# Other ticks for the attention phases beside the first unit of an MLP

### Which function is being tuned?

```python
scores = where(block_i >= block_j, q @ k.T / 8, -1e9)
attn = softmax(scores) @ v                       # (4, 8, 576, 64)
x = attn as (2304, 512)
h = x @ w_in                                     # 512 -> 2048
g = where(h >= 1, h, where(h <= -1, 0, (h + 1) ** 2 / 4))
x = g @ w_out                                    # 2048 -> 512
logits = x @ phi                                 # 32 slots
slot_input = softmax(logits, over tokens).T @ x
slot_out[e] = relu(slot_input[e] @ w1[e]) @ w2[e]
out = softmax(logits, over slots) @ slot_out
```

### What does the change do?

SC is the tick in which the scores of a phase are computed, `turn_at` the tick of VectorE's transposes of prob, and PV the tick of the products with v. Ticks count from M0 = 7, where the MLP starts. Before, phases 4 to 11 had their scores at ticks 4, 8, ... 32, and the other 36 every 121/35 = 3.46 ticks from tick 36. After, phases 4 to 7 have them at ticks 4, 11, 18 and 25, and the other 40 every 124/39 = 3.18 ticks from tick 33. The last phase has its scores at tick 157 in both. For phases 4 to 7 the turn comes 6 ticks behind the scores instead of 5, and the products with v 8 instead of 7. All tables that hang on these (loads of q, k and v, the side work of a unit) move with them; the work itself is the same.

```diff
         for a in range(PHASES):
             k = a - PRO_PHASES
-            SC.append(a if k < 0 else M0 - 3 + (4 * k if k < 8 else 32 + (k - 8) * 121 // 35))
+            SC.append(a if k < 0 else M0 - 3 + 7 * k if k < 4 else M0 + 26 + (k - 4) * 124 // 39)
         early = lambda a: a < PRO_PHASES
         scores_at = {SC[a]: a for a in range(PHASES)}
         sums_at = {SC[a] + (1 if early(a) else 3): a for a in range(PHASES)}
-        turn_at = {SC[a] + (2 if early(a) else 5): a for a in range(PHASES)}
-        PV = [SC[a] + (3 if early(a) else 7) for a in range(PHASES)]
+        turn_at = {SC[a] + (2 if early(a) else 6 if a < 8 else 5): a for a in range(PHASES)}
+        PV = [SC[a] + (3 if early(a) else 8 if a < 8 else 7) for a in range(PHASES)]
         pv_at = {PV[a]: a for a in range(PHASES)}
```

### What did one profiled run look like?

The page is one execution under the profiler, slowest core; times in us unless marked ns, Lnnn a source line. Parts: engine busy times, 40 slices in busy tenths (PEclk is TensorE's granted clock), DMA queues, the critical chain, the costliest instruction groups (busy, mean ns, idle before and its releaser), DMA issues.

```text
span 662.0 us, 20178 instructions
## 1 busy us (share of the span) xinstructions
PE 606.5 (92%) x8173; PEld 488.5 (74%) x8173; DVE 438.8 (66%) x1288; ACT 275.7 (42%) x913; POOL 170.7 (26%) x385
## 2 busy tenths in 40 slices
PE   2477889999999999999999999999999999999973
PEld 2366778788888888787878878788888988984321
DVE  4848788878778887777676867777785444334223
ACT  5646645454544455333435433353442332230102
POOL 2676351633322333132121313212231000000000
PEclk9999989999999999999999999999999999998998
DMA  8774357695344692346562274642442799686958
GB/s 265 221 230 145 114 172 249 223 329 164 127 160 135 213 276 81 105 128 186 184 228 62 91 220 129 212 164 62 118 148 71 289 429 404 255 325 240 369 225 286
DMA packets 41196, 132.97 MB, mean 201 GB/s; under 512 B 5392, under 2 KB 11536, under 8 KB 39440
## 3 DMA queue, kind: packets, MB, share of 16 engines
q1 hardware_dynamic: 40352, 130.37, 57.6%
q10 hardware_dynamic: 752, 1.31, 0.6%
HBM read 118.55 MB, written 13.11 MB: 199 GB/s over the span
## 4 chain that ended last, share of the span: by engine, by line
PE 83%; DVE 5%; issue 3%; DMA 3%; POOL 2%; ACT 2%; SPq 1%; ACTq 0%; DVEq 0%
PE banks L666 11%; PE banks L644 11%; PE banks L646 10%; PE banks L645 10%; PE banks L667 10%; PE banks L668 10%; PE banks L620 8%; PE banks L600 7%; DMA w_sb<-w 2%; PE banks L737 2%; DVE own L973 1%; POOL prob L1211 1%; PE banks L683 1%; PE banks L724 1%; PE banks L694 1%
## 5 line engine op out<-in xcount | busy, mean ns | idle before, releaser
L1211 POOL TENSOR_SCALAR prob<-prob,inv 128x224 f32<-128x224 f32 (+8 forms) x264 | 128.4, 505 | 319.1 <-DVE inv L998 319.1
L644 PE MATMUL banks<-x_hi,w_hi 128*128 128x384 f32 x384 | 135.4, 353 | 2.9 <-POOL w_lo L1218 1.4
L646 PE MATMUL banks<-x_hi,w_lo 128*128 128x384 f32 x384 | 130.0, 339 | 0.0
L645 PE MATMUL banks<-x_lo,w_hi 128*128 128x384 f32 x384 | 129.6, 338 | 0.1
L1023 DVE SCALAR_TENSOR_TENSOR g_full<-g_a 128x384 f32<-128x384 f32 x96 | 55.6, 579 | 96.4 <-ACT g_a L886 96.1
L666 PE MATMUL banks<-w_hi,g_hi 128*128 128x512 f32 x288 | 117.8, 409 | 0.3 <-DVE y_tok L1048 0.2
L864 ACT ACTIVATE prob<-banks,shift 128x224 f32<-128x224 f32 (+8 forms) x264 | 102.0, 404 | 37.4 <-DVE shift L982 33.5
L886 ACT ACTIVATE g_a<-banks,small 128x384 f32<-128x384 f32 x96 | 55.8, 581 | 140.8 <-PE banks L646 140.8
L668 PE MATMUL banks<-w_hi,g_lo 128*128 128x512 f32 x288 | 114.2, 396 | 0.0
L667 PE MATMUL banks<-w_lo,g_hi 128*128 128x512 f32 x288 | 114.1, 396 | 0.0
L620 PEld LDWEIGHTS banks<-prob_t,v_sb 64*64 64x64 f32 x3328 | 60.0, 139 | 37.2 <-issue 37.1
(11 more groups left out here) (103 smaller groups left out, 615.1 us busy)
## 6 DMA issues: line engine op xcount, KB each, us to landing
w_lo<-w_scr SPq DMA_DIRECT2D x40, 512.0 KB, 3.3
w_hi<-w_scr SPq DMA_DIRECT2D x40, 512.0 KB, 4.8
w_sb<-w SPq DMA_DIRECT2D x7, 2048.0 KB, 12.3
qk_sb<-qk SPq DMA_DIRECT2D x32, 384.0 KB, 5.2
w_sb<-w SPq DMA_DIRECT2D x21, 512.0 KB, 9.1
v_sb<-v SPq DMA_DIRECT2D x48, 192.0 KB, 4.1
v_sb<-v SPq DMA_DIRECT2D x32, 288.0 KB, 4.4
w_raw<-w_mlp SPq DMA_DIRECT2D x16, 512.0 KB, 5.4
```

Source lines behind the costliest of these rows:

```text
L644: pe.matmul(o, wh, xh, start=(c == 0), stop=False)
L645: pe.matmul(o, wh, xl, start=False, stop=False)
L646: mm = pe.matmul(o, wl, xh, start=False, stop=(c == DC - 1))
L1211: pool.tensor_scalar(v_, v_, inv[:, s, hd, n:n + 1], 1.0, ALU.mult, ALU.mult).then_inc(s_norm, 1)
```

### What were the times without the change?

| | before |
| --- | --- |
| time, median of 3 (lowest to highest) | 662.42 us (659.96 to 663.64) |
| profiled execution: time, span | 663.3 us, 662.0 us |
| TensorE matmuls busy | 606.5 us (92%) |
| VectorE busy | 438.8 us (66%) |
| ScalarE busy | 275.7 us (42%) |
| GpSimd busy | 170.7 us (26%) |
| mean granted clock of TensorE | 0.991 |

### Did it help?

Slower: a run takes 5.1% more time than it did.

The changed kernel takes 696.78 us (median of 4, 691.04 to 700.0) beside 662.85 us for the kernel before: 1.0511 times as long, with a 95% interval of 1.0434 to 1.0587. It is 34 us slower, where 653.5 us was forecast.

What follows compares the result with a forecast made beforehand. It took TensorE to be held up before the products with v beside the first unit, with VectorE running late there: 662.4 - 10.3 - 1.8 + 3 = 653.3 us; predicted 653.5 us, range 648.5 to 659.5.

Steps and rivals of the forecast that it cites:

- VectorE has room: Beside the later units: forty phases stand 8% closer, where VectorE was said to have room; no time was charged for it.
- The strongest way to the other side: Closer forty phases make products with v wait 0.4 us each, 16 us in all, giving 666 us; slower by over 0.5%: 0.06.
- the 3 us that the forecast itself takes back: First unit: shorter ticks make ScalarE wait longer than 2.4 us for raw weights, delaying the gates; 3 us added.
- a gain of 1.8 us: Beside the first unit, 80 to 100 us: granted clock 0.91 right after a wait; another 1.8 us to be had.
- The 10.3 us of waits before the products: First unit, 45 to 135 us: TensorE idle before products with v; nearly all of 10.3 us should go.
- one link of that chain, the transposes: First unit: VectorE does a weight's low part and two gate instructions before prob's transposes, so products start after 2.37 us idle.
- the matrix work is only moved: Whole kernel: no matmul is taken away, so at most some 12 us are to be had.

### Why was the prediction wrong?

**The main cause.** The closer forty phases (3.18 ticks apart instead of 3.46) met a unit's side work: its share of the soft mixture, four groups of matmuls beside the next unit, each of which VectorE has to read out of its bank (a drain). Products with v and side work share banks 2 and 3, and the side work may only stand in a tick that neither holds products nor follows them. With phases mostly three ticks apart that is the tick right before the next products, and, since scores come seven ticks ahead of products and sums three behind scores, it is also a tick with the scores and maxima of one phase and the sums of another. VectorE does these first, so the shared bank came free late: 17.6 us of waits that name a drain beside units 1 to 4, where the kernel before had one such wait, of 1.6 us. With the same ticks, but all the side work done first within the tick, the kernel took 670.78 us (1.0148) instead of 696.78 us (1.0511); the same order in the kernel before changed nothing clear of noise (660.46 us, 0.9980, 0.9957 to 1.0002). So most of the loss is shown to come from that order in those ticks: about 24 us of the 34 (3.6 of 5.1 points) by these two kernels. That size is less sure than the cause, since two kernels with the same collisions, one with the first four phases put back, one with two of them a tick later, took 1.0348 and 1.0384, for a reason that stays open. That VectorE takes instructions strictly in order is also what "TensorE: Matmul & The Clock Gate" of the Trainium skill says in "Architectural detail"; the trace agrees, with a drain that started 3.6 us after its matmul, behind maxima and sums that took the time between.

**"VectorE has room" beside units 1 to 4: the step that failed.** The prediction read the room from the busy share, 30.21 of 40 us, and took nothing for the closer phases. A share says that the queue has gaps, not that the instruction which frees a bank stands in front. VectorE's share of units 1 to 4 even fell (296.3 of 419.0 us after 283.7 of 380.5, 71% after 75%), and the place of its drains in the queue cost 17.6 us of waits.

**The strongest way to the other side** was put as 0.4 us for each of forty products, 16 us, and 666 us; with the 3 us that the forecast itself takes back it comes to 669. The waits did stand before the products, but at nine of them, up to 3.4 us each, and for banks; the sum was close (16 us against 17.6), by luck more than by its working, and the price of the clock was missing.

**The clock** was counted only as a gain of 1.8 us, for one stretch at 0.91 beside the first unit. The waits cost a second time. As an estimate, length times what the mean clock lacks is 12.7 us for units 1 to 4 (0.02 of 101.79, 103.45 and 105.84 us, 0.06 of 107.88 us), and 6.5 us in the first unit, where it had been 1.9. With all the side work first the clock of units 1 to 4 was 1.00 again in the traced execution, with no other change, so the lower clock there came with the waits. It did not come with each of them, as the last section shows.

**The 10.3 us of waits before the products, beside the first unit,** which the forecast took off in full (8.3 of them stood before the four respaced phases), did go (0.4 us left), and were worth nothing: the unit's idle time is 11.2 us where it was 11.0. In their place stand waits of the first layer for the gate, 8.5 us where it was 0.8, and of the scores for the exponentials, 2.2 us. The longest, in the changed kernel:

```profile
51.44 2.81 POOL L1218 TENSOR_TENSOR w_lo<-w_raw,w_hi 128x256 fp32r<-128x256 f32 x4
...
54.39 1.49 DVE L1041 TENSOR_TENSOR w_lo<-w_raw,w_hi 128x512 fp32r<-128x512 f32 x2 [1.60 <-POOL w_lo L1218]
...
56.86 1.27 DVE L973 TENSOR_REDUCE own<-banks 128x2 f32<-128x64 f32 x6
...
59.15 0.29 ACT L864 ACTIVATE prob<-banks,shift 128x32 f32<-128x32 f32 x1 [1.65 <-DVE shift L982]
...
61.32 1.10 ACT L880 ACTIVATE w_hi<-w_raw 128x1024 fp32r<-128x1024 f32 x1
...
62.27 0.62 ACT L886 ACTIVATE g_a<-banks,small 128x384 f32<-128x384 f32 x1
...
63.04 0.66 PE L644 MATMUL banks<-x_hi,w_hi 128*128 128x384 f32 x1 [4.38 <-ACT g_a L886]
```

VectorE waits for GpSimd's last low part of a weight, so the maxima are late; ScalarE waits for these with the exponentials, then splits a weight, and only then does the gate for which TensorE waits. The prediction had seen one link of that chain, the transposes, and priced it as if nothing stood behind it. The 3 us that it took back, for raw weights that would hold ScalarE longer and delay the gates, had the right place and another cause: ScalarE waited 2.8 us for them instead of 2.4. The chain is read from the trace; the one guess about it that was tried, that the tick of the scores is to blame, fell (8.9 us of waits for the gate with two phases moved by a tick). With the first four phases put back to four ticks and the other forty left close, the kernel took 688.33 us (1.0348): the respaced phases brought no gain, and the changed kernel with them is slower still, by an amount whose cause stays open.

**What was right:** the matrix work is only moved. With all the side work first, where the clock of units 1 to 4 is 1.00 as in the kernel before, TensorE is busy 387.9 us there instead of 377.7, so the phases brought some 10 us with them. As the first unit got only 5.1 us shorter in that run, it is left 1.5% slower than the kernel before, also without the collisions.

### What carries over to other kernels?

Before spacing a software pipeline more closely, write out by tick which instructions share an engine's queue with the one that frees a shared buffer; a period that divides the distances between the stages puts the same work into the same tick every time. A busy share of 75% does not say that such an instruction runs early. A wait that is removed counts only after looking at what the next engine in the chain waits for. And an idle gap in a matmul stream may have to be paid a second time, in a stretch at half the clock behind it: here 3.35 us of idleness were followed by some 6 us at 0.50.

### What was not expected of the hardware?

In the changed kernel, after a stretch in which TensorE was busy 0.40 of 3 us, the granted clock was 0.50 for two stretches of 3 us, and the second of these was fully busy. All told its matmuls took 16.5 us longer, beside 17.2 us more idle time.

But the length of a wait did not settle whether the clock fell. The wait for the running total at the sum of unit 2 is the same in three kernels: 3.01 us in the changed one, 3.29 us with the side work but not the running total moved ahead, and 3.29 us with two phases a tick later as well. The 3 us that begin about 1 us into the products behind it, in this order:

```profile
396.00:399.00 3.00, 3.00 (x29) 2.45 (x22) 2.12 (x5) 1.60 (x6) 0.00 (x0) 0.50 0.02 5
383.00:386.00 3.00, 3.00 (x41) 2.56 (x32) 2.20 (x5) 1.60 (x6) 1.35 (x3) 1.00 0.03 5
385.50:388.50 3.00, 3.00 (x53) 2.55 (x46) 1.34 (x4) 1.60 (x6) 1.26 (x3) 0.50 0.00 0
```

The clock is 0.50, 1.00 and 0.50. And a wait of only 1.76 us, at 278.43 in the changed kernel, was followed by 3 us at 0.64. So a clock price read from one execution holds for that execution.

The executions of the changed kernel spread over 9.0 us (691.04 to 700.0), those of the kernel before over 3.7 (659.96 to 663.64). Whether the uneven clock is the reason is not shown: with all the side work first, the four executions still spread over 6.8 us (667.29 to 674.08).
